# Retention attention and two mixtures of experts: gates as wide high/low matmuls inside attention, first weights split by three engines, W1 loads ahead of waiting W2 loads

**Profiler page.** One profiled execution on the slowest core, in us unless ns is written; L12 is line 12 of the kernel. 1 busy time (PEld: TensorE's weight loads), 2 busy tenths in 40 slices (PEclk: granted clock), 3 DMA queues, 4 the chain that ended last, 5 costly groups with the idle time before them and its releaser, 6 DMA issues.

```text
span 2103.7 us, 32041 instructions
## 1 busy us (share of the span) xinstructions
PE 1990.8 (95%) x11198; PEld 1791.8 (85%) x11198; DVE 1162.5 (55%) x1950; ACT 619.7 (29%) x1083; POOL 1083.6 (52%) x906
## 2 busy tenths in 40 slices
PE   8899988888888889999999999999999999999998
PEld 7797777777777778999989989898998898899997
DVE  3328754554554656656566566666656655422443
ACT  2323222222222233333333333333333333100222
POOL 5634454454454666666666676666555664111111
PEclk9759999999999999999999999999999999999999
DMA  9602434434434422112121121312222213411552
GB/s 249 153 25 81 131 110 130 128 112 130 132 108 130 131 71 91 61 62 78 60 78 62 60 81 53 103 61 78 72 90 90 90 60 104 147 40 40 206 190 100
DMA packets 123346, 209.06 MB, mean 99 GB/s; under 512 B 8911, under 2 KB 58063, under 8 KB 123281
## 3 DMA queue, kind: packets, MB, share of 16 engines
q1 hardware_dynamic: 118240, 192.68, 29.8%
q0 software_dynamic: 5040, 15.51, 2.2%
HBM read 160.03 MB, written 49.19 MB: 99 GB/s over the span
## 4 chain that ended last, share of the span: by engine, by line
PE 52%; DMA 19%; POOL 16%; issue 5%; SPq 4%; DVE 3%; ACT 0%; POOLq 0%; ACTq 0%; DVEq 0%
DMA w1raw<-in_moe_w 11%; PE bank L1410 8%; DMA w2raw<-in_moe_w 6%; PE bank L1256 6%; PE bank L1257 6%; PE bank L1258 6%; POOL Sf L482 6%; PE bank L1233 5%; POOL W2L L494 5%; PE bank L1237 5%; PE bank L1235 5%; POOL W1L L489 4%; SPq L398 3%; PE bank L1422 2%; PE bank L1421 2%
## 5 line engine op out<-in xcount | busy, mean ns | idle before, releaser
L1015 DVE SCALAR_TENSOR_TENSOR acc<-bank,Pw,acc 128x512 f32<-128x512 f32 x540 | 399.6, 750 | 218.9 <-PE bank L1258 211.2
L1256 PE MATMUL bank<-W2H,HH 128*128 128x512 f32 x1152 | 451.7, 392 | 11.7 <-DVE acc L1015 10.8
L1258 PE MATMUL bank<-W2H,HL 128*128 128x512 f32 x1152 | 452.1, 392 | 0.0
L1257 PE MATMUL bank<-W2L,HH 128*128 128x512 f32 x1152 | 452.0, 392 | 0.0
L1233 PE MATMUL bank<-XHa,W1H 128*128 128x384 f32 x960 | 343.0, 357 | 65.1 <-POOL W1L L489 63.1
L482 POOL TENSOR_TENSOR Sf<-w1raw 128x256 f32<-128x256 f32 x192 | 147.0, 766 | 492.2 <-DMA w1raw<-in_moe_w 491.3
L1235 PE MATMUL bank<-XLa,W1H 128*128 128x384 f32 x960 | 334.6, 349 | 0.0
L1237 PE MATMUL bank<-XHa,W1L 128*128 128x384 f32 x960 | 334.5, 348 | 0.0
L669 ACT ACTIVATE HH<-c 128x384 fp32r<-128x384 f32 x288 | 149.0, 525 | 520.9 <-PE bank L1258 269.2
L489 POOL TENSOR_TENSOR W1L<-w1raw,W1H 128x512 fp32r<-128x512 f32 x192 | 193.8, 1031 | 163.1 <-ACT W1H L646 163.1
L1256 PEld LDWEIGHTS bank<-W2H,HH 128*128 128x128 f32 x1152 | 217.5, 189 | 56.2 <-DVE acc L1015 12.1
(11 more groups left out here) (168 smaller groups left out, 2581.1 us busy)
## 6 DMA issues: line engine op xcount, KB each, us to landing
w1raw<-in_moe_w SPq DMA_DIRECT2D x96, 512.0 KB
w2raw<-in_moe_w SPq DMA_DIRECT2D x96, 512.0 KB
sorted_rows<-blank SPq DMA_DIRECT2D x147, 257.0 KB, 3.9
Wa<-in_moe_w SPq DMA_DIRECT2D x7, 2048.0 KB, 7.8
Wb<-in_moe_w SPq DMA_DIRECT2D x7, 2048.0 KB, 9.5
QK<-qk SPq DMA_DIRECT2D x24, 384.0 KB, 10.6
KV<-kv SPq DMA_DIRECT2D x24, 384.0 KB, 11.9
nxt<-sorted_rows POOLq DMA_DIRECT2D x23, 257.0 KB, 3.0
```

The costliest lines, as they stand in the source:

```text
L1015: ins = nc.vector.scalar_tensor_tensor(tile, psum, weight, tile, ALU.mult, ALU.add)
L1256: mm(dst, HH[:, h, tok], W2H[s][:, m, :], start=(m == 0), stop=False)
L1257: mm(dst, HH[:, h, tok], W2L[s][:, m, :], start=False, stop=False)
L1258: last = mm(dst, HL[:, h, tok], W2H[s][:, m, :], start=False, stop=(m == 1))
```

**Timings so far.**

- time, median of 3: 2105.26 us
- profiled execution, its own time: 2105.32 us
- its span: 2103.7 us
- mean granted clock of TensorE: 0.961
- PE (TensorE matmul) busy: 1990.8 us, 95%
- PEld (TensorE weight load) busy: 1791.8 us, 85%
- DVE (VectorE) busy: 1162.5 us, 55%
- POOL (GpSimd) busy: 1083.6 us, 52%
- ACT (ScalarE) busy: 619.7 us, 29%
- HBM: 99 GB/s over the span

**Task.**

```python
def _attn_ref(q, k, v):                      # 4 x 8 x 576 x 64
    scores = scale * np.matmul(q, k.transpose(0, 1, 3, 2))
    Dmat = np.where(rel >= 0, gamma[:, None, None] ** rel[None, :, :], 0.0)
    return np.matmul(scores * Dmat[None], v)

def _moe_ref(x, w_gate, w1, w2):             # N, D, E, F = 2304, 512, 8, 1024
    logits = x @ w_gate
    logits = logits - logits.max()
    P = np.exp(logits)
    for _ in range(8):
        P /= P.sum(1, keepdims=True) + 1e-09
        P /= P.sum(0, keepdims=True) + 1e-09
        P *= N / E
    for e in range(E):
        h = np.maximum(x @ w1[e], 0.0)
        out += P[:, e:e + 1] * (h @ w2[e])

# x = attention, rows of tokens; then _moe_ref (dense, every expert);
# then _moe2_ref: the same sizes, each token only through its argmax expert
```

**Patch.** Each gate is now one product of 384 tokens: the gate weights, split in a high and a low part and padded with zeros to 128 columns, are the stationary operand, and the tokens' high and low parts the moving one. Five of the six such gates run inside attention, between chunks, and the sixth as four f32 matmuls in step 0. ScalarE and VectorE split the tokens, and VectorE transposes the result and adds its two parts. The sums of the first W1 move on GpSimd behind attention's last chunk, and the third low part goes to VectorE. On SyncE, W1 of the next step is issued ahead of the wait for W2's buffer (or right behind the W2 load), and blank pages wait for the W2 load alone.

```diff
@@ SyncE
-            def load_pair(sb, e, q):
+            def load_ahead(sb, e, q):
                 k = step_no(sb, e, q)
-                sp.wait_ge(s_w1l, 3 * k - 1)
-                load_w1(e, q)
+                if q in (1, 2):
+                    sp.wait_ge(s_w1l, 3 * k + 2)
+                    load_w1(e, q + 1)
                 sp.wait_ge(s_w2l, k)
                 load_w2(e, q)
-
-            def pair_landed(sb, e, q):
-
-                sp.wait_ge(s_w1raw, 16 * (step_no(sb, e, q) + 1))
+                if q == 0:
+                    load_w1(e, q + 1)
+                if q == NQ - 1 and not fixed(k, K - 1):
+                    if fixed(e, E - 1):
+                        load_w1(0, 0)
+                    else:
+                        sp.dma_start(w1raw[:, :, :], w1v[1:E][e, 0]).then_inc(s_w1raw, 16)
+
+            def landed(sb, e, q):
+
                 sp.wait_ge(s_w2raw, 16 * (step_no(sb, e, q) + 1))
+
+            def blank_pages(e, q):
+                for i in range(q * FILL // NQ, (q + 1) * FILL // NQ):
+                    sp.dma_start(sorted_rows[bass.ds(((e - 1) * FILL + i) * P, P), :], blank[:, :]).then_inc(s_blank, 16)
...
             load_w1(0, 0)
+            sp.wait_ge(s_gate, NG - 1)
             load_w2(0, 0)
             sp.dma_start(wg2s[:, :, :], wg2.rearrange("(a p) e -> p a e", p=P)).then_inc(s_wg2, 16)
+            sp.wait_ge(s_w1l, 2)
+            load_w1(0, 1)
...
-            with sp.Fori(1, E) as e:
+            with sp.Fori(1, E - 1) as e:
                 for q in range(NQ):
-                    load_pair(0, e, q)
-                    pair_landed(0, e, q)
-                    for i in range(q * FILL // NQ, (q + 1) * FILL // NQ):
-                        sp.dma_start(sorted_rows[bass.ds(((e - 1) * FILL + i) * P, P), :],
-                                     blank[:, :]).then_inc(s_blank, 16)
+                    load_ahead(0, e, q)
+                    landed(0, e, q)
+                    blank_pages(e, q)
...
@@ GpSimd
-                if c in (1, 2):
-                    w1_sum(0, 2 * c - 2)
-                    w1_sum(0, 2 * c - 1)
-                if c >= 3:
-                    w1_lo(0, 0, c - 3)
+                if c == 4:
+                    for i in range(4):
+                        w1_sum(0, i)
+            w1_lo(0, 0, 0)
+            w1_lo(0, 0, 1)
...
@@ ScalarE
+        GATES = ((0, 0, 3), (0, 1, 9), (1, 0, 13), (2, 0, 17), (1, 1, 20), (2, 1, 23))
...
+            def gate_hi(g):
+
+                sb, half, n = GATES[g]
+                act.wait_ge(s_x, 2 + n + 1)
+                if g > 0:
+                    act.wait_ge(s_gate, g)
+                for a in (0, 2):
+                    nc.scalar.activation(GH[:, a:a + 2, :], Xf[sb][:, a:a + 2, half, :], ACT.Copy).then_inc(s_gh, 1)
...
@@ VectorE
+            def gate_tokens(g):
+
+                m = 2 * GATES[g][0] + GATES[g][1]
+                dve.wait_ge(s_gate, g + 1)
+                for k in range(P // SQ):
+                    nc.vector.transpose(LX[k * SQ:(k + 1) * SQ, m * TPB:(m + 1) * TPB, :],
+                                        bank[RB][0:SQ, 0:W].rearrange("r (t k i) -> r k t i", t=TPB, k=P // SQ)[:, k, :, :]
+                                        ).then_inc(s_lgt, 1)
...
+            dve.wait_ge(s_w1h, 3)
+            dve.wait_ge(s_w1l, 2)
+            nc.vector.tensor_tensor(W1L[0][:, 6:14, :], Sf[:, :, :, :].rearrange("p i a f -> p (i a) f"),
+                                    W1H[0][:, 6:14, :].bitcast(F32), ALU.subtract).then_inc(s_w1l, 1)
...
@@ TensorE
-            def gate(t):
-
-                half, at = t % TS // TPB, t % TPB * P
+            def gate(g):
+
+                sb, half, _ = GATES[g]
+                if g == 0:
+                    pe.wait_ge(s_wgh, 4)
+                else:
+                    pe.wait_ge(s_lgt, g * P // SQ)
+                pe.wait_ge(s_gl, 2 * g + 2)
                 for a in range(ND):
-                    last = mm(bank[RB][:, t * E:(t + 1) * E], Xf[t // TS][:, a, half, at:at + P], wgraw[:, a, :],
-                              start=(a == 0), stop=(a == ND - 1), skip_group_check=True)
-                return last
-
-            pe.wait_ge(s_wg1, 16)
-            for c in range(NC):
-                chunk(B - 1, c, c < NC - 1)
-                gate(c)
+                    mm(bank[RB][:, 0:W], WGA[:, a, :], GH[:, a, :], start=(a == 0), stop=False)
+                    last = mm(bank[RB][:, 0:W], WGB[:, a, :], GL[:, a, :], start=False, stop=(a == ND - 1))
+                last.then_inc(s_gate, 1)
+
+            def last_gate():
+
+                pe.wait_ge(s_lgt, (NG - 1) * P // SQ)
+                sb, half, _ = GATES[NG - 1]
+                for a in range(ND):
+                    last = mm(bank[RB][0:SQ, 0:W], wgp[:, a, :], Xf[sb][:, a, half, :],
+                              start=(a == 0), stop=(a == ND - 1))
+                last.then_inc(s_gate, 1)
+
+            for n in range(B * NC):
+                chunk(n // NC, n % NC, n < B * NC - 1)
+                for g in range(NG - 1):
+                    if n == GATES[g][2] + 2:
+                        gate(g)
...
                     if k == 0:
-                        after = {1: lambda: gates(6), 6: lambda: gates(8), 5: lambda: gates(10), 2: lambda: gates(12),
-                                 7: lambda: gates(14), 3: lambda: gates(16).then_inc(s_lg, 1)}
+                        after[7] = last_gate
```

More of the change, by code:

```diff
@@ L49 @@
 PICK = NG - 2
+SQ = 32
 assert P < PICK * W // E
@@ L150, in build @@
         assert a == at_small
+        GH, _ = place("GH", [P, ND, W], F32R, at_x + 3 * 4 * NK * W)
+        GL, _ = place("GL", [P, ND, W], F32R, at_x + 8 * 4 * NK * W)
+        WGA, a = place("WGA", [P, ND, P], F32R, at_raw + 4 * 4 * 2 * P)
+        WGB, a = place("WGB", [P, ND, P], F32R, a)
+        assert a == at_w1b
         KV, QK = [], []
@@ L217, in build @@
         diag, a = place("diag", [P, P], F32, a)
+        wgp, a = place("wgp", [P, ND, SQ], F32, a)
+        LX, a = place("LX", [P, NT, SQ], F32, a)
+        lg, a = place("lg", [P, NT, E], F32, a)
         ident = ktab[:, 0:P]
@@ L305, in build @@
         s_hhi, s_hlo, s_l2 = sem("s_hhi"), sem("s_hlo"), sem("s_l2")
-        s_lg, s_dve = sem("s_lg"), sem("s_dve")
+        s_dve = sem("s_dve")
+        s_wgz, s_wgh, s_gh, s_gl, s_gate, s_lgt = (sem(f"s_{x}") for x in ("wgz", "wgh", "gh", "gl", "gate", "lgt"))
         s_mx, s_gmx, s_nmx, s_exp = sem("s_mx"), sem("s_gmx"), sem("s_nmx"), sem("s_exp")
@@ L386, in _ @@
             load_w1(0, 0)
+            sp.wait_ge(s_gate, NG - 1)
             load_w2(0, 0)
             sp.dma_start(wg2s[:, :, :], wg2.rearrange("(a p) e -> p a e", p=P)).then_inc(s_wg2, 16)
+            sp.wait_ge(s_w1l, 2)
+            load_w1(0, 1)
             for q in range(1, NQ):
-                load_pair(0, 0, q)
+                load_ahead(0, 0, q)
             sp.wait_ge(s_blank0, 2)
-            with sp.Fori(1, E) as e:
+            with sp.Fori(1, E - 1) as e:
                 for q in range(NQ):
-                    load_pair(0, e, q)
-                    pair_landed(0, e, q)
-                    for i in range(q * FILL // NQ, (q + 1) * FILL // NQ):
-                        sp.dma_start(sorted_rows[bass.ds(((e - 1) * FILL + i) * P, P), :],
-                                     blank[:, :]).then_inc(s_blank, 16)
-            with sp.Fori(0, E) as e:
+                    load_ahead(0, e, q)
+                    landed(0, e, q)
+                    blank_pages(e, q)
+            for q in range(NQ):
+                load_ahead(0, E - 1, q)
+                landed(0, E - 1, q)
+                blank_pages(E - 1, q)
+            with sp.Fori(0, E - 1) as e:
                 for q in range(NQ):
-                    load_pair(1, e, q)
+                    load_ahead(1, e, q)
+            for q in range(NQ):
+                load_ahead(1, E - 1, q)
             with sp.Fori(0, E // 2) as e:
                 for q in range(NQ):
-                    load_pair(2, e, q)
+                    load_ahead(2, e, q)
             def load_expert(p, hidden_done=None, outputs_done=None):
@@ L424, in _ @@
                 for q in range(NQ):
-                    load_pair(2, e, q)
-                    pair_landed(2, e, q)
+                    load_ahead(2, e, q)
+                    landed(2, e, q)
                     if e == E // 2:
@@ L430, in _ @@
                         sp.dma_start(Wb[0][:, 2 * q:2 * q + 2, :], w2f[first][:, 2 * q:2 * q + 2, :]).then_inc(s_w2[0], 16)
-            with sp.Fori(E // 2 + 2, E) as e:
+            for e in range(E // 2 + 2, E):
                 for q in range(NQ):
-                    load_pair(2, e, q)
+                    load_ahead(2, e, q)
             load_expert(1, (s_p4, K))
@@ L687, in _ @@
             act.wait_ge(s_x, 2)
-            for b in range(B - 1):
-                for c in range(NC):
[L690 to L701, removed]
+            def gate_hi(g):
```

(94 more changed lines are left out.)

**Outcome.** The kernel now needs 6.8% less time.

The changed kernel takes 1961.68 us, median of 4 runs (1953.59 to 1963.83); the kernel before took 2104.1 us in 4 runs beside them. The ratio is 0.9317, 95% interval 0.9288 to 0.9346: 142 us less. The profiled execution took 1960.25 us with a span of 1958.1 us, 145.6 us under the span before, at a mean granted clock of 0.989 instead of 0.961.

A forecast was written before the change was run, and what follows sets the result against it. The prediction took the kernel after attention to be meant to be bound by TensorE, at 78 matmuls a step, and the blank-row steps by a chain of waits. It summed 2105 - 115 - 35 = 1955 us, range 1930 to 1990.

The forecast's parts named there:

- The blank-page steps: After attention, 28 steps with blank rows: issuing W1 ahead of W2's landing and those rows saves 4.1 us each, 115 us.
- The end of attention and step 0: From attention's end through step 0: moved sums and wide gates end step 0 earlier, counted as 35 us.
- its two cases (43 and 20): End of step 0: 43 us saved if the clock stays high, about 20 us if it stays halved.
- the stall of about 6 us on the first W1: At attention's end: a chunk waits behind W1's sums on GpSimd; moving them behind attention removes about 6 us.
- come out of this at half clock: At attention's end: TensorE leaves the wait at half clock, where a pair of gate tiles takes 3.21 us.
- The way to the other side: Wide gates stall attention some 10 us, loads and blank rows collide, steps stay at 20 us: near 2115 us; slower 0.02.

The follow-up runs named there:

- The attention part alone: The changed kernel with the old order of loads put back, gates, sums and first weights as changed: 2085.88 us, ratio 0.9836 to the kernel before.

**Why the prediction was right.**

**The main cause.** In the first super-block, from the second expert on, each W1 load (512 KB of weights) had to wait until W2 had landed and five or six blank pages had been issued. Together with the sums and low parts on GpSimd this made a serial chain of 19.6 to 20.2 us a step, where the 78 matmuls of a step need 15.5 us. The new order of loads alone brought the kernel from 2120.19 to 1995.65 us (ratio 0.9384) on one chip; between the two traces of before and after, steps 7 to 31 give 109 of the 145.6 us of the span.

**The blank-page steps, forecast at 28 steps times 4.1 us, 115 us.** The mechanism and the price were right: steps run at 15.51 us, TensorE is 100% busy at a clock of 1.00 and waits for W1 no more, and steps 7 to 30 gave 4.08 us each. The number of steps was wrong. Steps 4 to 6 carry pages too, but were as slow after the change as before it (54.7 us for the three before, 54.4 after). Twenty-four steps gave 98 us. The last one, step 31, gave another 11.4 us by a way that the prediction does not have: the late W1 held up ScalarE, then VectorE's split of the next super-block's tokens and the accumulation behind it, and TensorE stood still for 8.52 us. That the sum of 109 us came near 115 is in part luck.

**Which wait mattered.** The prediction named two things W1 gets ahead of, W2's landing and the pages. The change also puts it, for two steps of four, ahead of the wait for W2's buffer. That is worth nothing here: with W1 always behind the W2 load, but ahead of the pages, the kernel took 1996.58 us beside 1995.65. Taking away only the wait for landing, with the pages still ahead of W1, gave 34 us (18 to 44) on one chip, where the whole order of loads gave 124 on another. In that run W1 landed in 6.2 to 7.3 us, with W2 and five or six pages in flight ahead of it; it took 4.7 to 5.6 us behind the pages alone (the kernel before), and 4.5 to 5.0, up to GpSimd's first work on it, behind W2 alone (the kernel with W1 always behind W2). The page "DMA: Bandwidth & Descriptors" of the Trainium skill (section "Queues, rings and completion order") says that each DMA engine takes a queue row's descriptors in ring order; these landing times are in keeping with that, for they are longest where most stands ahead.

**The end of attention and step 0, forecast at 35 us, between 20 and 43.** The first W1 product ran at 94.2 us (forecast 92) and step 0 ended at 107.4 (forecast 105, before 147.8): 40.4 us. 5 us of it went again in steps 1 to 6, 3.7 us of them in step 1, where TensorE waits 3.71 us for the row maximum's chain on VectorE and then runs at half clock for 5 us. 35.4 us stayed. That this is the 35 of the forecast is luck, for the prediction took a value between its two cases (43 and 20) and did not have the loss in step 1. The attention part alone gave 34 us (30 to 40) on another chip (ratio 0.9836).

**What in it did the work.** The wide gates did most. Alone they shortened step 0 from 34.2 to 12.3 us and gave 29 us (ratio 0.9854, interval 21 to 41 us). The six pairs of 8-column f32 gate tiles cost 19 us of their own in step 0, of which the last gate takes 2.7 back; and with them the clock read 0.50 through the whole of it, while PE was 6.00 of 6.00 us busy. With the wide gates alone the clock came back to 1.00 ahead of step 0, even behind a stall.

The prediction listed the stall of about 6 us on the first W1 as a term of its own, and had TensorE "come out of this at half clock". In the trace of before the half clock did not come from the stall: the clock fell between 74 and 75 us, and the stall began at 79.4. In two other traces, of the order of loads alone and of the wide gates alone, it did fall in the stall. What the term is worth alone is open. With only the sums moved, so that the stall was gone, the clock stayed at 0.50, step 0 ended at 146.3 us instead of 147.8, and the time fell by 13.7 us (ratio 0.9935, interval 8 to 19 us), more than the trace shows. On top of the wide gates the traces start step 0 8 to 16 us earlier with the sums moved, on different chips; the times give 34 us for both together and 29 for the gates alone.

**The rest.** About 4 us came from steps 83 to 87 of the third super-block, where the old order also waited for landing, with the prefetch of an expert in place of the pages: steps 84 to 87 took 16.3 to 16.9 us, now 15.5. The prediction had left this out. About 1 us was lost between steps 31 and 71 and about 2 us behind the last step; that was not pursued.

**The way to the other side**, gates that stall attention, and loads and pages that collide so that steps stay at 20 us, did not occur: PE was 6.00 of 6.00 us busy in every window from 50 to 86 us, DMA engines rose only from a mean share of 0.44 to 0.47 between 500 and 600 us, and W1 was there in time.

**What to carry to other kernels.**

When a chain of waits shows no matmul and returns with a fixed period, price the loop piece by piece and compare it with the matmul time of a step. A transfer that everything waits for goes ahead of bulk writes in the same queue; taking away one wait of the loop, with the bulk still ahead, gave about a quarter here. Before a saving is multiplied by a number of steps, look at the length of every step: three of the 28 here lost nothing, and one lost almost three times as much as the others. A busy share of 100% for TensorE can hide a half clock: read the granted clock beside it, and the number of matmuls in the window. Before a stall is blamed for a half clock, look which of the two came first.

**What the runs showed of the hardware that was not expected.**

In the kernel before, from 86 to 146 us, TensorE has no idle time in the profile (24.00 of 24.00 and 36.00 of 36.00 us busy), and the granted clock reads 0.50 all the time, the lower of its two levels. In step 0, from 113.6 us on, groups of 8-column f32 matmuls, each with a 128 x 128 weight load, stand there between matmuls of 384 columns. With the gate as matmuls of 384 columns the clock came back: between 107 and 108 us, during the fifth gate, where the wide gates ran alone, and at 100 us, within step 0, in the changed kernel. The tiles are not the only thing that goes with it: with the wide gates alone the last chunks of attention ran at 0.50, too, fully busy from 92 to 104 us and without such tiles, though such chunks had run at 1.00 up to the stall. The page "TensorE: Matmul & The Clock Gate" of the Trainium skill (section "What's actually happening") says the clock follows how busy the array has been recently; here the busy time of the profile was full and the clock stayed at its lower level, so busy time as the profile counts it does not tell which level will be granted. Why the tiles hold it down was not isolated.

What comes before a fall of the clock can be short. In the kernel before, and with the sums moved, it fell within about 1 us of the end of an idle time of 0.64 and 0.65 us. With the order of loads alone the same 0.64 us, before 73.64 us, were not followed by a fall; there it came between 78 and 79 us, at the start of a stall of 8.56 us.

The serial chain's length also differed between traces: 19.7 us a step in the kernel before, 19.9 with the wide gates alone on a second chip, and 20.2 in two kernels with the old loads on a third, while steps bound by TensorE took 15.5 us wherever they were traced. The loop is the same in these kernels, but what runs ahead of it is not, so that the chip makes the difference is likely and not shown.
